# Router products of five dense blocks on VectorE instead of TensorE

### Which function is being tuned?

```python
def _moe_ref(x, w_gate, w_val, w_out, rms_g):      # dense layer, 512 -> 1536 -> 512
    rms = np.sqrt(np.mean(x * x, axis=-1, keepdims=True) + 1e-06)
    xn = x / rms * rms_g
    g = xn @ w_gate
    silu = g * (1.0 / (1.0 + np.exp(-g)))
    val = xn @ w_val
    return (silu * val @ w_out).astype(np.float32)

def _moe2_ref(x, modality_id, w_gate, modality_bias, w1, w2):   # E = 8, F = 1024
    logits = x @ w_gate + modality_bias[modality_id]            # the router products
    e_idx = np.argmax(logits, axis=1)
    logits_s = logits - logits.max(-1, keepdims=True)
    probs = np.exp(logits_s)
    probs /= probs.sum(-1, keepdims=True) + 1e-09
    gate_w = probs[np.arange(N), e_idx]
    out = np.zeros((N, D), dtype=np.float32)
    for e in range(E):
        mask = e_idx == e
        h = np.maximum(x[mask] @ w1[e], 0.0)
        out[mask] = gate_w[mask, None] * (h @ w2[e])
    return out
```

### What was edited?

The router's matrix is turned in DRAM into eight rows of 512 (`router_cols`), and each row is loaded into all 128 partitions, into eight places that are free during the dense blocks (`router_row`): three over `x2T`, two behind the chunks of weights, one in a former gap, two in `wo_stage` after the last piece of output weights. For the blocks 0 to 4, VectorE forms the router products from `x2` and these rows, 24 fused multiply-and-sum instructions to a block, six in each of the steps 1 to 4 of the next block (`dots`). TensorE and ScalarE do nothing for the router there. The sixth block keeps its transposes and router products. The diff is cut to its core.

```diff
@@ memory @@
+    router_cols = nc.dram_tensor("router_cols", [E, DM], F32).ap()
...
+            with ExitStack() as overlaid:
+                sb(overlaid, "under_router_pair", [P, n_first * FF])
+                router_pair = sb(overlaid, "router_pair", [P, 2, DM])
...
-        sb("under_h", [P, DM])
+        router_one = sb("router_one", [P, DM])
         x2 = sb("x2", [P, TB, ROW])
         x2T = sb("x2T", [P, KT, BLK])
+
+    flat = x2T[:, :, :].rearrange("p k t -> p (k t)")
+    router_row = ([flat[:, e * DM:(e + 1) * DM] for e in range(KT * BLK // DM)] + [g.router_pair[:, n, :] for n in range(2)]
+                  + [router_one[:, :]] + [wo_stage[:, n, :] for n in range(2)])
+    products = [sq[:, :], g.row_tile[:, TB * DM:TB * DM + DM]]
@@ sync: loads @@
         for c in range(NF):
             if c == 2:
                 load_x(1)
+                sp.dma_start(g.router_cols[:, :], g.router_w.rearrange("k e -> e k"), allow_slow_non_contiguous=True).then_inc(router_turned, 16)
+            if c == 8:
+                sp.wait_ge(router_turned, 16)
+                for e in range(E - 2):
+                    sp.dma_start(router_row[e], g.router_cols[e:e + 1, :].partition_broadcast(P).rearrange("p o n -> p (o n)")).then_inc(router_in, 16)
             if c >= 2:
                 sp.wait_ge(wo_lo_done, c - 1)
             sp.dma_start(wo_stage[:, c % 2, :], wo_v[:, c, :]).then_inc(wo_in[c % 2], 16)
...
+        sp.wait_ge(wo_lo_done, NF)
+        for e in range(E - 2, E):
+            sp.dma_start(router_row[e], g.router_cols[e:e + 1, :].partition_broadcast(P).rearrange("p o n -> p (o n)")).then_inc(router_in, 16)
         store_rows(0)
@@ tensor @@
         def routing(i, f):
-            if 1 <= f <= KT:
-                transpose_x2(i, f - 1, False)
-            elif f == KT + 1:
-                route_logits(i)
-            elif f == KT + 3:
+            if f == KT + 3:
                 route_before(i)
@@ scalar @@
         def routing(i, f):
-            if 1 <= f <= KT:
-                evac_x2T(i, f - 1, False)
-            elif f == KT + 2:
+            if f == KT + 2:
                 route_exp(i)
@@ vector @@
         def choose(i):
             steps[:] = [0, route_step, ROUTE_STEPS]
-            dve.wait_ge(logits_done, i + 1)
-            link(i, nc.vector.tensor_tensor(small[:, LG], psM[:, 0:TB * E].rearrange("p (t e) -> p t e", e=E),
+            if at(i, LAST):
+                dve.wait_ge(logits_done, 1)
+                raw = psM[:, 0:TB * E].rearrange("p (t e) -> p t e", e=E)
+            else:
+                dve.wait_ge(dot_done, (i + 1) * TB * E)
+                raw = small[:, DOT]
+            link(i, nc.vector.tensor_tensor(small[:, LG], raw,
                                             g.bias_all[:, bass.ds(i * TB, TB), :], ALU.add))
...
+        def dots(i, part):
+            for m in range(part * TB * E // KT, (part + 1) * TB * E // KT):
+                t, e = m // E, m % E
+                if e == 0 or m == part * TB * E // KT:
+                    dve.wait_ge(x2_done, i * TB + t + 1)
+                if m >= 2:
+                    dve.wait_ge(dot_done, i * TB * E + m - 1)
+                nc.vector.tensor_tensor_reduce(out=products[m % 2], in0=x2[:, t, 0:DM], in1=router_row[e], scale=1.0, scalar=0.0,
+                                               op0=ALU.mult, op1=ALU.add, accum_out=small[:, DOT, t, e:e + 1]).then_inc(dot_done, 1)
+
         def routing(i, f):
-            if f == KT + 1:
+            if 1 <= f <= KT:
+                if f == 1:
+                    dve.wait_ge(router_in, 16 * E)
+                dots(i, f - 1)
+            elif f == KT + 1:
                 choose(i)
             elif f == KT + 2:
                 weigh(i)
```

More of the change, by code:

```diff
@@ L648, in attention_moe_program @@
             g.held, g.row_pair = mctx, row_pair
+            g.router_w, g.router_cols, g.router_pair, g.row_tile = router_w, router_cols, router_pair, row_tile
             g.x_stored, g.B = x_stored, B
@@ L722, in dense_and_expert_phase @@
         hT_lo = sb("hT_lo", [P, 2, BLK], F32R)
-        sb("under_h", [P, DM])
+        router_one = sb("router_one", [P, DM])
         x2 = sb("x2", [P, TB, ROW])
         x2T = sb("x2T", [P, KT, BLK])
+    flat = x2T[:, :, :].rearrange("p k t -> p (k t)")
+    router_row = ([flat[:, e * DM:(e + 1) * DM] for e in range(KT * BLK // DM)] + [g.router_pair[:, n, :] for n in range(2)]
+                  + [router_one[:, :]] + [wo_stage[:, n, :] for n in range(2)])
+    assert len(router_row) == E
+    products = [sq[:, :], g.row_tile[:, TB * DM:TB * DM + DM]]
     sb = sb_in(g.held)
@@ L789, in dense_and_expert_phase @@
     x2_stored = sem("x2_stored")
+    router_turned, router_in = sem("router_turned"), sem("router_in")
+    dot_done = sem("dot_done")
     x2t_done, x2t_evac = sem("x2t_done"), sem("x2t_evac")
@@ L824, in dense_and_expert_phase @@
     LAST = NBLK - 1
-    LG, HOT, SHIFT, EXPD, RANK, EQ = range(6)
+    LG, HOT, SHIFT, EXPD, RANK, EQ, DOT = range(7)
     EID, ENDED, SPENT, S1, S2, CHANGED, SOME = range(7)
@@ L1057, in down_dense, with transpose_x2, route_logits @@
             mm.then_inc(d_done, 1)
[L1059 to L1064, removed]
+        def transpose_x2(k):
+            if k >= 2:
+                pe.wait_ge(x2t_evac, k - 1)
             for t in range(TB):
                 if k == 0:
-                    pe.wait_ge(x2_done, i * TB + t + 1)
-                mm = nc.tensor.transpose(bank[:, t * P:(t + 1) * P], x2[:, t, k * P:(k + 1) * P], g.ident[:, :])
+                    pe.wait_ge(x2_done, LAST * TB + t + 1)
+                mm = nc.tensor.transpose(last_banks[k][:, t * P:(t + 1) * P], x2[:, t, k * P:(k + 1) * P], g.ident[:, :])
             mm.then_inc(x2t_done, 1)
-        def route_logits(i):
-            pe.wait_ge(x2t_evac, i * KT + KT)
+        def route_logits():
+            pe.wait_ge(x2t_evac, KT)
             for t in range(TB):
@@ L1195, in step @@
                 transpose_row(1, 1)
-                transpose_x2(LAST, 2, True)
-                transpose_x2(LAST, 3, True)
+                transpose_x2(2)
+                transpose_x2(3)
                 transpose_h(0)
-                route_logits(LAST)
+                route_logits()
                 return
@@ L1217, in _ @@
         pe.wait_ge(slots_done, LAST)
-        transpose_x2(LAST, 0, True)
-        transpose_x2(LAST, 1, True)
+        transpose_x2(0)
+        transpose_x2(1)
         pe.wait_ge(tab_early, 1)
@@ L1264, in hid_high, with evac_x2T @@
             nc.scalar.copy(hT_hi[:, f % 2, :], hid[:, f % 2, :]).then_inc(hid_hi, 1)
-        def evac_x2T(i, k, last):
-            act.wait_ge(x2t_done, i * KT + k + 1)
-            nc.scalar.copy(x2T[:, k, :], (last_banks[k] if last else psM)[:, 0:BLK]).then_inc(x2t_evac, 1)
+        def evac_x2T(k):
+            act.wait_ge(x2t_done, k + 1)
+            nc.scalar.copy(x2T[:, k, :], last_banks[k][:, 0:BLK]).then_inc(x2t_evac, 1)
         def route_exp(i):
@@ L1357, in step @@
             if at(s, 0):
-                evac_x2T(LAST, 2, True)
-                evac_x2T(LAST, 3, True)
+                evac_x2T(2)
+                evac_x2T(3)
             split2(s)
@@ L1378, in _ @@
         split1(0)
-        evac_x2T(LAST, 0, True)
-        evac_x2T(LAST, 1, True)
+        evac_x2T(0)
+        evac_x2T(1)
         act.wait_ge(tab_early, 1)
```

### Where does the old version spend its time?

One profiled execution on the slowest core, in us unless ns is written; L12 is line 12 of the kernel. 1 busy time (PEld: TensorE's weight loads), 2 busy tenths in 40 slices (PEclk: granted clock), 3 DMA queues, 4 the chain that ended last, 5 costly groups with the idle time before them and its releaser, 6 DMA issues. The chain is left out here.

```text
span 1038.9 us, 19500 instructions
## 1 busy us (share of the span) xinstructions
PE 1011.4 (97%) x6356; PEld 906.3 (87%) x6357; DVE 478.3 (46%) x1081; ACT 407.6 (39%) x662; POOL 124.6 (12%) x168
## 2 busy tenths in 40 slices
PE   7999999999899999999999999999999999999995
PEld 5897988979799999999999999999988888888884
DVE  5795976968743412322321422421356442554521
ACT  4674766747632322222231321322234332533520
POOL 6850000000000000100100100100102211212120
PEclk9999999999999999999999999999999999999998
DMA  9943234201121001000100100100051333335310
GB/s 224 205 131 78 57 79 84 61 21 41 54 75 47 15 1 43 20 0 0 61 0 0 61 0 0 61 0 2 31 182 63 132 116 119 125 121 196 121 45 30
DMA packets 85710, 70.21 MB, mean 68 GB/s; under 512 B 65683, under 2 KB 65943, under 8 KB 85656
## 3 DMA queue, kind: packets, MB, share of 16 engines
q1 hardware_dynamic: 80440, 52.68, 18.4%
q0 software_dynamic: 5216, 16.84, 4.9%
HBM read 124.42 MB, written 14.81 MB: 134 GB/s over the span
## 5 line engine op out<-in xcount | busy, mean ns | idle before, releaser
L1404 DVE TENSOR_TENSOR hid<-psV,silu 128x384 f32<-128x384 f32 x72 | 40.1, 557 | 230.5 <-ACT silu L1257 230.5
L1257 ACT ACTIVATE silu<-psG 128x384 f32<-128x384 f32 x72 | 35.4, 492 | 255.3 <-PE psV L1041 255.3
L1041 PE MATMUL psG<-xT_hi,first_chunks 128*128 128x384 f32 x576 | 128.2, 344 | 1.4 <-DVE xT_lo L1397 1.4
L1041 PEld LDWEIGHTS psG<-xT_hi,first_chunks 128*128 128x128 f32 x576 | 102.5, 190 | 4.7 <-ACT xT_hi L1251 1.8
L1041 PE MATMUL psV<-xT_hi,last_chunks 128*128 128x384 f32 x432 | 99.3, 338 | 0.0
L1055 PE MATMUL psO<-wo_hi,hT_lo 128*128 128x512 f32 x216 | 85.2, 394 | 0.0
L1055 PE MATMUL psO<-wo_hi,hT_hi 128*128 128x512 f32 x216 | 85.2, 394 | 0.0
L1055 PE MATMUL psO<-wo_lo,hT_hi 128*128 128x512 f32 x216 | 84.9, 393 | 0.0
L1406 DVE TENSOR_TENSOR hT_lo<-hid,hT_hi 128x384 fp32r<-128x384 f32 x72 | 40.2, 558 | 84.7 <-ACT hT_hi L1264 84.7
L1041 PEld LDWEIGHTS psV<-xT_hi,last_chunks 128*128 128x128 f32 x432 | 77.5, 188 | 0.0
L325 PE MATMUL psKV<-phi,v_one 128*65 128x256 f32 (+1 forms) x320 | 72.6, 379 | 1.1 <-DVE x_out L565 0.8
(11 more groups left out here) (249 smaller groups left out, 2238.4 us busy)
## 6 DMA issues: line engine op xcount, KB each, us to landing
raw_weights<-in_moe_w_dram SPq DMA_DIRECT2D x42, 2048.0 KB
routed_rows<-x SPq DMA_DIRECT2D x6, 774.0 KB, 4.4
row_tile<-attn_rows SPq DMA_DIRECT2D x6, 768.0 KB, 5.6
k_nat<-in_k_dram SPq DMA_DIRECT2D x16, 256.0 KB, 3.4
v_one<-in_v_dram SPq DMA_DIRECT2D x16, 256.0 KB, 5.1
q_nat<-in_q_dram SPq DMA_DIRECT2D x16, 256.0 KB, 3.3
attn_rows<-x_out SPq DMA_DIRECT2D x16, 256.0 KB, 2.2
stage<-in_moe_w_gate_dram POOLq DMA_DIRECT2D x8, 384.0 KB, 4.9
```

Of the source, the lines that this page charges most:

```text
L1041: mm = nc.tensor.matmul(bank[:, 0:BLK], w[k][:, f * P:(f + 1) * P], x[:, k, :], start=(n == 0), stop=(n == PARTS * KT - 1))
L1257: nc.scalar.activation(silu[:, f % 2, :], psG[f % 2][:, 0:BLK], ACT.Silu).then_inc(silu_done, 1)
L1404: nc.vector.tensor_tensor(hid[:, f % 2, :], psV[f % 2][:, 0:BLK], silu[:, f % 2, :], ALU.mult).then_inc(hid_done, 1)
```

### How fast was the old version?

| | |
|---|---|
| median of 3 executions | 1044.1 us (1041.23 to 1044.27) |
| profiled execution | 1040.69 us, its span 1038.9 us |
| TensorE busy | 1011.4 us, 97% of the span, mean granted clock 0.992 |
| VectorE busy | 478.3 us, 46% |
| ScalarE busy | 407.6 us, 39% |
| hidden tile, product on VectorE (L1404) | 72 x 557 ns |
| hidden tile, low half on VectorE (L1406) | 72 x 558 ns |
| load of a piece of the output weights | 12 x 256 KB, median 2.7 us to landing |

### Did it help?

Change in run time: +1.0%.

With the change the kernel takes 1056.38 us (median of 4 executions, 1050.36 to 1058.85) against 1044.18 us before: a ratio of 1.0105, 95% interval 1.0079 to 1.0132. It is about 1% slower, where 2% faster was forecast. The profiled execution of after took 1050.36 us, the shortest of the four, so its trace shows the loss at its smallest.

The account below looks back on a forecast made before the run. The prediction took TensorE, 97% busy, to bound the dense blocks. Five blocks at 3.95 us gave 19.8 us saved, with VectorE's added work and the new loads hidden: 1024.3 us, range 1020 to 1030.

Parts of the forecast that it names:

- the gain on TensorE: Dense blocks: transposes (4 x 0.32 us) and router products (2.67 us) leave TensorE's chain, 3.95 us a block, 19.8 us over five.
- VectorE has the room: Dense-block step: six products (4.4 us) plus hidden-tile work and wait make about 6.1 us, under TensorE's 6.32 us.
- the squares: Existing VectorE instructions, same fused multiply-and-sum on 128x512, one every 0.73 us, used to price the added products.
- The eight broadcasts: Loads of the turned router rows into all partitions, during block 0: as long as weight loads, 2.7 us.
- the size of the turning: Router turned in DRAM during block 0: 4,096 four-byte elements, estimated 10 us from the modality load's 5.8 us.
- the lead of a weight load: Block 0: a weight load is issued about a step and a half ahead, which should cover the 10 us turning.
- The strongest way to the other side: Block 0: turning takes 40 us instead of 10, weight loads behind it stall some 27 us, kernel 1051 us; slower 0.04.

### Why was the prediction wrong?

**The main cause.** The loss is the one transfer that turns the router's matrix in DRAM. Issued ahead of the third piece of output weights in the same queue, it kept that piece from landing for 43.4 us, where a piece takes 2.7 us. ScalarE stood 32.4 us, and through silu and hidden tile TensorE stood 24.4 us in block 0. Added by itself to the kernel before, this transfer costs 30 us (1072.58 against 1042.73 us); with it issued 70 us earlier, during attention, the changed kernel takes 1019.82 us, 2% less than the kernel before, instead of 1% more.

**Right: the gain on TensorE.** The prediction took 3.95 us of transposes and router products off each of five blocks, 19.8 us. Measured between the first products of block 1 and of block 5, four blocks take 308.8 us (392.98 to 701.77) instead of 326.1 us (363.59 to 689.72), 4.3 us a block:

```profile
363.59 0.88 PE L1041 MATMUL psG<-xT_hi,first_chunks 128*128 128x384 f32 x4
...
689.72 0.88 PE L1041 MATMUL psG<-xT_hi,first_chunks 128*128 128x384 f32 x4
```

```profile
392.98 0.88 PE L1062 MATMUL psG<-xT_hi,first_chunks 128*128 128x384 f32 x4
...
701.77 0.88 PE L1062 MATMUL psG<-xT_hi,first_chunks 128*128 128x384 f32 x4
```

In the five steps that lost work it is 4.03 us (35.40 to 31.37 us); the rest is a few hundredths in each of the other steps, for which no run gives a reason. The table is worked out from the starts of the first products of the blocks in the timelines.

| stretch, us | before | after | turning during attention |
|---|---|---|---|
| up to block 0 | 286.8 | 287.6 | 287.0 |
| block 0 | 76.8 | 105.4 | 76.9 |
| blocks 1 to 4 | 326.1 | 308.8 | 308.8 |
| block 5 and experts | 349.2 | 346.8 | 343.8 |
| span | 1038.9 | 1048.6 | 1016.5 |

**Right: VectorE has the room.** It said that six products a step take 4.4 us and fit under TensorE's step. They take 3.7 us, because each waits only for the one two before it, while the squares from which the 0.73 us were read wait for one another. VectorE is left with 0.91 us of idle time a step, and TensorE waits for none of it. The eight broadcasts, put at 2.7 us each, landed after 3.0 to 6.7 us; no engine's list of waits has an entry for them.

**Wrong: the size of the turning.** This step failed. The prediction counted elements: 2,304 of eight bytes had landed in 5.8 us, so 4,096 of four bytes should take 10 us, within the lead of a weight load. Timed in a queue of its own, the turning took 36 us during attention and 43 us beside the weight loads. The lead was about right: 11 us (43.4 us to landing less 32.4 us of waiting). The count was not what mattered. The same 4,096 elements, turned by walking the source row by row, landed in 12.3 us and cost nothing (1044.17 us); read into SBUF they landed in 6.7 us. Only the walk that the change has, eight long rows gathered in steps of 32 bytes and written four bytes at a time next to one another, was slow. A transfer with another shape was taken as the yardstick, and the range of 1020 to 1030 us was built as if it held.

**Named, and given too little weight.** The strongest way to the other side was put as 40 us of turning, 27 us of stall and 1051 us. That mechanism came, and nearly its figures: 43.4 us until the piece landed, 24.4 us of stall and 1050.4 us in the profiled execution, though the median is 1056.4 us. Slower had got a chance of 4%.

**What the stall cost besides its length.** Block 0 is 28.5 us longer, not 24.4. Behind the stall TensorE's granted clock was 0.50, the lower of its two levels, and the nine matmuls of the next group took 3.97 us (334.99 to 338.96) instead of 2.09 us:

```profile
309.67 0.87 PE L1062 MATMUL psV<-xT_hi,last_chunks 128*128 128x384 f32 x4
334.99 0.77 PE L1076 MATMUL psO<-wo_hi,hT_hi 128*128 128x512 f32 x1 [24.45 <-DVE hT_lo L1418]
...
338.96 0.88 PE L1062 MATMUL psG<-xT_hi,first_chunks 128*128 128x384 f32 x4
```

That is 1.9 us. Of the rest, 1.7 us lies in the first two steps of block 0: the granted clock was 0.50 from 285 to 290 us, against 0.97 before, and the first four matmuls took 1.62 us instead of 0.94 us. This comes without the turning too: with only an unturned copy of the router added to the kernel before, which stalls nobody, the first four matmuls take the same 1.62 us at a clock of 0.50. The stretch behind block 4 gave 2.4 us instead of the 4 us or more that one block is worth; the mean clock there was lower too (0.83 against 0.91 in the 20 us behind the dense layer).

**Two ways of holding up.** With the turning at the same moment but in ScalarE's queue the kernel takes 1040.9 us: about 15 us of the loss is the order in one queue, and about 21 us is what the turning costs from another queue too, the distance that remains to 1019.82 us. Those 21 us lie in block 0 (98.4 against 76.9 us): 15.4 us are TensorE's waits, and behind them its granted clock was down to 0.50. The first figure compares two sets of runs, so it is rough.

**What stays open.** The executions of the changed kernel spread from 1050 to 1059 us. The trace of the shortest has a stall of 24.4 us, that of a 1080 us execution with the turning alone 31.2 us; that the turning's own time differs from run to run fits, but only these two were traced. Why the walk matters so much is not settled. The Trainium skill (DMA: Bandwidth & Descriptors, Why a DMA increments its semaphore by 16 and not by 1) says that a transfer uses as many engines, up to 16, as divide its slowest dimension on both sides: eight for eight rows, 16 for 512. The packets agree as far as they go, with 4,104 and 4,112 more than before, eight and 16 beyond the elements. By that figure, as an estimate, half the engines make the transfer twice as long; 36 or 43 us against 12.3 us is more than that. The time that the packets took, added over the engines, says so too, since fewer engines alone would leave that sum as it is. The packets of the slow walk took 386 us during attention (65.2% of 16 engines for 37 us) and 306 us beside the weight loads (43.5% for 44 us). In the 14 us around the row-by-row turning all packets together, those of the weight pieces included, took 190 us (0.85 of 16 engines). So a single element took longer in the slow walk, and no run shows why. The changed kernel with the row-by-row turning was not run; I estimate from the two measurements that it would come near 1020 us.

### What carries over to other kernels?

A small transfer is priced by its shape, not by its bytes or its count of elements: when a change brings a transfer of single elements, look for one in the profile with the same sides and the same walk, and if there is none, put its time in the range. Ask what stands behind it in its queue and who waits for that; one issued early, or walked with many short rows outermost, costs nothing where the other costs 30 us. Work moved to an engine with room is read from one step: the sum of its pieces against the step of the engine that bounds.

### What was not expected of the hardware?

4,096 elements of four bytes took 36 to 43 us, 12.3 us or 6.7 us, in the same number of packets to within eight, depending on the order of the walk and on whether they ended in DRAM or SBUF. While the slow one ran, the DMA engines were shown 93 to 98% busy at 0 to 1 GB/s for 15 us, and pieces of 256 KB from another queue took up to 34.5 us beside it, against 2.7 us alone. The fused multiply-and-sum on 128x512 came every 0.61 us when it did not wait for its predecessor, and every 0.73 us, in the squares, when it did.
